# A fixed first expert, rows that carry token and gate, and a dense layer in rank order

### What is the reference?

```python
# attention: B=4, H=8, S=768, D=64, 4 sink keys, window 128
keep = is_sink | in_window
a = softmax(where(keep, q @ k.T / sqrt(D), -1e9))
x = (a @ v) -> [3072, 512]
# experts: E=8, F=1024
logits = x @ w_gate + modality_bias[modality_id]
e_idx = argmax(logits, axis=1)
gate_w = softmax(logits)[arange(N), e_idx]
for e in range(E):
    mask = e_idx == e
    if not mask.any():
        continue
    out[mask] = gate_w[mask, None] * (relu(x[mask] @ w1[e]) @ w2[e])
# dense layer: d_ff=2048
h = out @ w_in
y = (h * clip(h + 3, 0, 6) / 6) @ w_out
```

### Which lines change?

The room test gives expert 0 at least one tile, with or without tokens. Its weights are loaded during attention and split by ScalarE and GpSimd in and behind the gating stage. x_plain is stored during attention. Each row of x_all gets two more columns, token number and gate, which travel through x_sorted; the gate is applied as the expert tile leaves PSUM, and each tile is stored at the rank of its first row in y_ranked, so that the ranks have no gaps. The dense layer takes chunks of 512 ranks with plain loads, and its outputs are scattered to their tokens. The first chunk is loaded anew in each tile step. Both dense weights are loaded after tile 0.

```diff
# SyncE, in attention (store_x(b) waits for its heads)
+                    if i % HALF == 1 and i > HALF:
+                        store_x(i // HALF - 1)
+                    if i == 2:
+                        load_w1(0)
+                        load_w2(0)
# SyncE, behind attention
-            sp.wait_ge(first_known, 1)
-            first_expert = sp.value_load(first[0:1, 0:1], min_val=0, max_val=NE - 1)
-            load_w1(first_expert)
-            load_w2(first_expert)
+            sp.wait_ge(gate_ready, 1)
+            sp.dma_start(gate_plain.rearrange("(p t) o -> p (t o)", p=P), gate[:]).then_inc(gate_stored, 16)
             sp.wait_ge(routed, 1)
...
+            def load_ranked(m, loaded):
+                sp.dma_start(yd[m % 2][:], y_rows[:, m * SUB:(m + 1) * SUB, :]).then_inc(loaded, 16)
...
             sp.wait_ge(scattered, 16 * TILES)
             sp.wait_ge(xe_half, 2)
             load_rows(1)
-            sp.dma_start(w_in_raw[:], w_in_v).then_inc(wd_loaded, 16)
             with sp.Fori(0, ETILES) as k:
                 with sp.If(k < total):
+                    sp.wait_ge(y_stored, k * 16 + 16)
+                    load_ranked(0, yd_first)
                     more = plan_at(sp, 4, k, 0, 1)
...
-                    sp.dma_start(y_rows[:, bass.ds(k * (TE // P), TE // P), :], ye[:]).then_inc(y_stored, 16)
+                    start = sp.value_load(starts[0:1, bass.ds(k, 1)], min_val=0, max_val=N)
+                    sp.dma_start(y_ranked[bass.ds(start, TE), :].rearrange("(r p) m -> p r m", p=P), ye[:]
+                                 ).then_inc(y_stored, 16)
...
                     with sp.If(k < 1):
+                        sp.dma_start(w_in_raw[:], w_in_v).then_inc(wd_loaded, 16)
                         sp.dma_start(w_out_raw[:], w_out_v).then_inc(wd_loaded, 16)
# GpSimd
+            nc.gpsimd.memset(iota_n[:, 0, 0:1], -1.0)
...
+            for j in range(J1):
+                split_w1(j)
+            for j in range(J1):
+                split_w2(j, 0)
             pool.wait_ge(zeroed, 16 * FILLS)
+            pool.wait_ge(gate_ready, 1)
             pool.wait_ge(slots_ready, 1)
...
+                if t == 3 * EARLY:
+                    pool.wait_ge(gate_stored, 16)
+                    pool.wait_ge(first_gates_ready, 1)
+                    for r in range(TE // P):
+                        nc.gpsimd.indirect_dma_start(out=meta_gate[:, r:r + 1], out_offset=None, in_=gate_plain,
...
-            pool.wait_ge(w2_low, W2_BY_DVE)
-            for j in range(W2_BY_DVE, J1):
-                split_w2(j, 0)
...
-            pool.wait_ge(y_stored, total * 16 + 16)
-            pool.sem_inc(y_complete, 1)
-            gather(0)
+            pool.wait_ge(yd_first, total * 16)
+            pool.sem_inc(yd_whole, 1)
...
+            for m in range(N // T2):
+                scatter(m)
# ScalarE, in the gating chunks
+                if i < J1:
+                    nc.scalar.copy(w1_hi[:, :, i * P:(i + 1) * P], w1_raw[:, :, i * P:(i + 1) * P]).then_inc(we_high, 1)
+                elif i < 2 * J1:
+                    nc.scalar.copy(w2_hi[:, i - J1, :], w2_raw[:, i - J1, :]).then_inc(we_high, 1)
# ScalarE, in the expert tiles (the wait in it is the same as before)
                                 if j == 1:
                                     act.wait_ge(w1_loaded, (before + 1) * (16 * KC))
...
-                    nc.scalar.copy(ye[:, 0, :], bank[4][:]).then_inc(y_act, 1)
+                    act.wait_ge(gate_loaded, 16 * (TE // P))
+                    act.wait_ge(meta_ready, k + 1)
+                    nc.scalar.activation(ye[:, 0, 0:DM], bank[4][:], ACT.Copy, scale=meta_gate[:, bass.ds(2 * k, 1)]).then_inc(y_act, 1)
# VectorE, between the one-hot and the counts (moved up from behind the first rows)
+            dve.wait_ge(exp_ready, 1)
+            link(nc.vector.reduce_sum(r_one[:, 2], r_tok[:, 1], AX.X))
+            link(nc.vector.tensor_scalar(r_one[:, 5], r_one[:, 2], 1e-9, None, ALU.add))
+            link(nc.vector.reciprocal(gate[:], r_one[:, 5]))
+            nc.vector.tensor_copy(x_all[:, :, :, DM + 1], gate[:].rearrange("p (b u) -> p b u", b=NB)).then_inc(gate_ready, 1)
# VectorE, at the end of an expert tile
+                    dve.wait_ge(yd_first, k * 16 + 16)
...
+                    nc.vector.tensor_copy(ye[:, :, DM], meta_id[:, bass.ds(2 * k, 2)])
+                    nc.vector.tensor_scalar(ye[:, 1, 0:DM], bank[5][:], meta_gate[:, bass.ds(2 * k + 1, 1)], None, ALU.mult).then_inc(y_dve, 1)
# TensorE, dense input
-                    last = nc.tensor.transpose(turn_bank(m, c)[:, r * P:(r + 1) * P], yg[:, r, c * P:(c + 1) * P], ident[:])
+                    last = nc.tensor.transpose(turn_bank(m, c)[:, r * P:(r + 1) * P], yd[p][:, r, c * P:(c + 1) * P], ident[:])
```

More of the change, by code:

```diff
@@ L68, in attention_to_experts_program @@
         plan = keep("plan", [P, 6 * ETILES + 1], I32)
-        first = keep("first", [P, 1], I32)
-        first_rows = keep("first_rows", [P, TE // P], I32)
+        starts = keep("starts", [P, ETILES], I32)
+        meta_id = keep("meta_id", [P, 2 * ETILES + 2])
+        meta_gate = keep("meta_gate", [P, 2 * ETILES + 2])
+        token_at = keep("token_at", [P, TILES], I32)
+        yd_even = keep("yd_even", [P, SUB, YW])
+        first_rows = keep("first_rows", [P, TE // P], I32)
+        first_gates = keep("first_gates", [P, TE // P], I32)
+        raw = ExitStack()
+        w1_raw = raw.enter_context(nc.sbuf_tensor("w1_raw", [P, KC, F1], F32))
+        w2_raw = raw.enter_context(nc.sbuf_tensor("w2_raw", [P, J1, DM], F32))
+        ye = raw.enter_context(nc.sbuf_tensor("ye", [P, TE // P, YW], F32))
         a = ExitStack()
@@ L188, in sd @@
             return d.enter_context(nc.sbuf_tensor(name, shape, dt))
+        yd_odd = sd("yd_odd", [P, SUB, YW])
+        od = sd("od", [P, SUB, DM])
+        relu3 = sd("relu3", [P, 2, T2])
+        g6 = sd("g6", [P, 2, T2])
+        g_hi = sd("g_hi", [P, 2, T2], F32R)
+        g_lo = sd("g_lo", [P, 2, T2], F32R)
+        sd("below", [P, KC * F1 + J1 * DM + TE // P * YW - SUB * YW - SUB * DM - 8 * T2])
+        yd = (yd_even, yd_odd)
         w_in_lo = sd("w_in_lo", [P, KC, F2], F32R)
@@ L251, in attention_to_experts_program @@
         wg_split = sem("wg_split")
+        wg_step = sem("wg_step")
+        gate_stored = sem("gate_stored")
+        first_gates_ready = sem("first_gates_ready")
+        gate_loaded = sem("gate_loaded")
+        starts_known = sem("starts_known")
         xt_used = sem("xt_used")
@@ L258, in attention_to_experts_program @@
         counted = sem("counted")
-        first_known = sem("first_known")
+        gate_ready = sem("gate_ready")
+        meta_ready = sem("meta_ready")
+        token_ready = sem("token_ready")
         slots_ready = sem("slots_ready")
@@ L291, in attention_to_experts_program @@
         wd_out_low = sem("wd_out_low")
-        yd_first = [sem(f"yd_first{r}") for r in range(SUB)]
-        yd_loaded = sem("yd_loaded")
-        yd_gated = sem("yd_gated")
+        yd_first = sem("yd_first")
+        yd_whole = sem("yd_whole")
+        yd_loaded = [sem("yd_loaded0"), sem("yd_loaded1")]
         yd_turned = sem("yd_turned")
@@ L331, in turn_bank @@
         def turn_bank(m, c):
-            return bank[2 + c] if isinstance(m, int) and m == 0 else bank[2 + c % 2]
+            return bank[(2, 3, 6, 7)[c]] if isinstance(m, int) and m == 0 else bank[2 + c % 2]
         w_in_v = w_in.rearrange("(c p) f -> p c f", p=P)
@@ L376, in zero_rows @@
             def zero_rows(rows, r):
-                sp.dma_start(rows[:, bass.ds(2 * r, 2), :], zeros[:].rearrange("p (r m) -> p r m", r=2)).then_inc(zeroed, 16)
+                w = rows.shape[2]
+                sp.dma_start(rows[:, bass.ds(2 * r, 2), :], zeros[:, 0:2 * w].rearrange("p (r m) -> p r m", r=2)).then_inc(zeroed, 16)
             def fill(r):
-                zero_rows(*((x_rows, r) if r < X_FILLS else (y_rows, r - X_FILLS + N // TE)))
+                zero_rows(*((x_rows, r) if r < X_FILLS else (y_rows, r - X_FILLS)))
             def all_keys_head(n, b, h):
@@ L387, in all_keys_head, with load_w1, load_w2, store_x @@
                 sp.dma_start(a_v[:], v[n, :, :, :]).then_inc(a_loaded, 16)
+            def load_w1(expert):
+                for c in range(KC):
+                    sp.dma_start(w1_raw[:, c, :], w1[expert, c * P:(c + 1) * P, :].rearrange("(o p) f -> p (o f)", o=1)
+                                 ).then_inc(w1_loaded, 16)
+            def load_w2(expert):
+                for j in range(0, J1, 2):
+                    sp.dma_start(w2_raw[:, j:j + 2, :], w2[expert, j * P:(j + 2) * P, :].rearrange(
+                        "(j p) m -> p j m", p=P)).then_inc(w2_loaded, 16)
+            x_tiles = x_plain.rearrange("(b u p) m -> p b u m", p=P, u=BLOCKS)
+            HALF = HB // 2
+            def store_x(b):
+                sp.wait_ge(pair_out, (b + 1) * HALF)
```

(167 more changed lines are left out.)

104 lines of the change are left out of this document (38 added, 66 removed).

### What does the profiler show before the change?

How to read it: one execution, slowest core, us unless ns; L and a number is a source line. 1 busy time by engine, 2 the same in 40 slices (tenths; PEclk the granted TensorE clock), 3 DMA queues, 4 the chain that set the end, 5 groups by cost and what they waited for, 6 DMA issues and landing times.

```text
span 1167.6 us, 17935 instructions
## 1 busy us (share of the span) xinstructions
PE 1099.3 (94%) x6226; PEld 912.5 (78%) x6227; DVE 426.1 (36%) x1054; ACT 386.0 (33%) x754; POOL 127.2 (11%) x155
## 2 busy tenths in 40 slices
PE   6999999945999999999977999999999999999998
PEld 4777777624888998899966887887887887887886
DVE  4545555584122233222336333223323223323222
ACT  3555555513112233211433442222222222222222
POOL 4000000028100012000214231000000100000000
PEclk9999999966999999999998999999999999999999
DMA  7565560537931215111112002001000100000000
GB/s 242 162 204 175 169 207 11 218 106 280 401 114 36 72 36 180 59 49 36 36 62 65 1 20 81 10 1 47 27 1 36 36 0 36 0 0 36 1 1 36
DMA packets 44419, 95.92 MB, mean 82 GB/s; under 512 B 7376, under 2 KB 11472, under 8 KB 43856
## 3 DMA queue, kind: packets, MB, share of 16 engines
q1 hardware_dynamic: 40368, 82.14, 20.9%
q0 software_dynamic: 4000, 13.11, 3.4%
HBM read 54.35 MB, written 40.89 MB: 82 GB/s over the span
## 4 chain that ended last, share of the span: by engine, by line
PE 89%; DVE 3%; DMA 2%; ACT 2%; POOL 1%; issue 1%; POOLq 0%; SPq 0%; DVEq 0%; ACTq 0%
PE banks L1405 21%; PE banks L1391 21%; PE banks L1340 13%; PE banks L1353 12%; PE banks L1205 7%; PE banks L1167 5%; PE banks L1186 5%; DMA w_raw<-in_w 2%; PE banks L1292 1%; PE banks L1328 1%; PE banks L1378 1%; PE banks L1216 1%; DVE g_lo L1134 1%; DVE g L1131 1%; ACT relu L737 1%
## 5 line engine op out<-in xcount | busy, mean ns | idle before, releaser
L1131 DVE SCALAR_TENSOR_TENSOR g<-relu,banks 128x512 f32<-128x512 f32 x96 | 66.1, 688 | 286.1 <-ACT relu L737 286.1
L737 ACT ACTIVATE relu<-banks,three 128x512 f32<-128x512 f32 x96 | 66.1, 689 | 294.2 <-PE banks L1391 294.2
L1405 PE MATMUL banks<-w_out_hi,g_hi 128*128 128x512 f32 x384 | 152.7, 398 | 2.9 <-DVE g_lo L1134 2.9
L1391 PE MATMUL banks<-yt_hi,w_in_hi 128*128 128x512 f32 x384 | 149.5, 389 | 1.5 <-DVE yt_lo L1113 1.5
L1405 PE MATMUL banks<-w_out_lo,g_hi 128*128 128x512 f32 x384 | 149.8, 390 | 0.0
L1405 PE MATMUL banks<-w_out_hi,g_lo 128*128 128x512 f32 x384 | 149.7, 390 | 0.0
L1391 PE MATMUL banks<-yt_hi,w_in_lo 128*128 128x512 f32 x384 | 149.5, 389 | 0.0
L1391 PE MATMUL banks<-yt_lo,w_in_hi 128*128 128x512 f32 x384 | 149.4, 389 | 0.0
L1340 PE MATMUL banks<-xe_hi,w_hi 128*128 128x256 f32 x448 | 128.8, 287 | 6.2 <-DVE xe_lo L1065 4.3
L1340 PE MATMUL banks<-xe_lo,w_hi 128*128 128x256 f32 x448 | 127.7, 285 | 0.0
L1340 PE MATMUL banks<-xe_hi,w_lo 128*128 128x256 f32 x448 | 127.6, 285 | 0.0
(11 more groups left out here) (189 smaller groups left out, 1624.0 us busy)
## 6 DMA issues: line engine op xcount, KB each, us to landing
qk_raw<-in_qk_t SPq DMA_DIRECT2D x16, 778.0 KB, 5.7
w_raw<-in_w SPq DMA_DIRECT2D x24, 512.0 KB, 12.3
x_sorted<-zeros SPq DMA_DIRECT2D x20, 512.0 KB, 7.0
xe<-x_sorted SPq DMA_DIRECT2D x14, 512.0 KB, 4.0
y_sorted<-ye SPq DMA_DIRECT2D x14, 512.0 KB, 3.0
v_raw<-in_v SPq DMA_DIRECT2D x16, 384.0 KB, 8.2
x_plain<-x_all SPq DMA_DIRECT2D x4, 1536.0 KB, 13.0
out_y<-od SPq DMA_DIRECT2D x6, 1024.0 KB, 4.3
```

Source lines behind the costliest of these rows:

```text
L737: nc.scalar.activation(relu3[:, j % 2, :], bank[j % 2][:], ACT.Relu, bias=three[:]).then_inc(f_relu, 1)
L1131: nc.vector.scalar_tensor_tensor(g6[:, j % 2, :], relu3[:, j % 2, :], 6.0, bank[j % 2][:], ALU.min, ALU.mult).then_inc(g6_ready, 1)
L1391: last = nc.tensor.matmul(bank[j % 2][:], w[:, c, j * P:(j + 1) * P], y[:, p, c, :], start=n == 0, stop=n == 3 * KC - 1)
L1405: last = nc.tensor.matmul(bank[4 + r][:], g[:, j % 2, r * P:(r + 1) * P], w[:, j, :], start=j == 0 and n == 0, stop=j == J2 - 1 and n == 2)
```

### What were the times without the change?

| what | value |
|---|---|
| median of three runs | 1170.47 us |
| profiled execution, its time / its span | 1169.48 / 1167.6 us |
| mean granted TensorE clock | 0.974 |
| TensorE (PE) busy | 1099.3 us, 94% |
| VectorE (DVE), ScalarE (ACT), GpSimd (POOL) busy | 426.1, 386.0, 127.2 us |
| chain that ended last | PE 89%, DVE 3%, DMA 2%, ACT 2% |

### What did the forecast say?

TensorE, busy 94% of the span, was taken as the bound, so only its gaps count. 1170.5 - 13 (step to dense layer) - 4 (first tile) + 2.5 (reload 1.5; constants, attention and tail 1) = 1156 us, range 1147 to 1172.

### What happened to the run time?

The kernel now needs 1.7% more time.

The changed kernel took 1190.39 us, the median of four runs (1190.02 to 1190.68), against 1170.38 for the kernel before beside it: a ratio of 1.017, 95% interval 1.0153 to 1.0188. It is 20 us slower. The forecast was 1156, in a range of 1147 to 1172.

A forecast was written before the change was run, and what follows sets the result against it.

The forecast's parts named there:

- The sum: Whole kernel: 1170.5 - 13 - 4 + 2.5 = 1156 us.
- the wait for the reload: After tile 0: 8 MB of dense weights go out ahead of the first-chunk load tile 1 needs; 1.5 us lost.
- the step to the dense layer: Experts to dense layer: turns start at 605.7 us, first product near 610.7 instead of 623.52; about 13 us less.
- the first tile: Routing with first expert tile: weight load and splits leave the path, second tile's turn moves from 303.09 to about 299; 4 us less.
- the tail: End of the kernel, counted together with constants and attention: 1 us lost.
- The rival: First expert tile: expert 0 without tokens runs empty, ScalarE waits for weights, some 40 us lost, about 1195; slower given 0.22.

### Why was the prediction wrong?

**The main cause.** The change makes every expert tile wait until the first dense chunk has been loaded anew, and in tile 1 this reload stands in full DMA queues behind what is left of some 13 MB of weights, rows and results. It takes 23.95 us from issue to landing, where the median of such loads is 5.4; VectorE waits 13.4 us for it, TensorE 11.9, and TensorE then goes on at a granted clock of 0.50. With the first two reloads left out the kernel took 1175.23 us instead of 1190.39: 15.2 of the 20 us by which it had become slower.

The sum had promised 14.5 us less, and the two profiled executions lie 21.3 us apart the other way. Of these 35.8 us, 12.5 are the wait for the reload (1.5 forecast, 14.0 read from the stores of tiles 1 and 2), 10.6 the step to the dense layer (a gain of 13 forecast, 2.4 measured), 3.4 the first tile (4 and 0.6), and the rest the tail, the first dense products and the handing over from tile to tile (1 forecast with constants and attention, 10.2 measured).

**Right: the gain at the first tile, as far as it went.** The prediction said that the weights no longer matter there, that the scatters of the tokens do, and that the turn of the second tile would move from 303.1 us to about 299. It moved to 298.1. That it came so close is in part luck: the scatters began at 255.5 us, where 257.5 was forecast, and from the end of the last one to the turn it took 6.4 us, where 5.5 was allowed. But TensorE now waits 4.4 us for the second tile's rows, and its next twelve matmuls take 4.61 us instead of about 2.8. So 2.0 of the 5.0 us reach the end of tile 0 on TensorE (304.69 against 306.74; 303.97 + 2.77 before), and the store of tile 0 is issued only 0.6 earlier.

**Mis-sized: the wait of tile 1 for the reload.** It was in the sum with 1.5 us, as 8 MB of dense weights ahead of one load. The mechanism was right, the size was not: it cost 11.7 us in tile 1 and 2.3 in tile 2. No working was given for 1.5; it fits a queue that is empty at the end of tile 0. In fact 4 MB of the second expert's weights had started at 297.8 us. The change did not bring them forward: the kernel before had issued them at 296.5 us, its store of tile 0 took 9.6 us to land as well, and from 290.3 to 307.8 us its DMA engines already show a busy share of 0.97. What the change did was to put the first dense weight, w_in (308.7 us instead of 290.3), and the reload behind them. The store of tile 0 took 9.51 us, and the reload could be issued only behind it, at 316.8. From 307 to 331 us the DMA engines show a busy share of 1.03 at 382 GB/s. At that rate 4 + 8 + 1 MB with a result and a tile's rows (14.7 million bytes) take 38 us, from 297.8 to 336; the reload landed at 340.7, and tile 1's last product had ended at 328.6. From the reload's issue to its landing the engines moved 8.9 million bytes (370 GB/s over 23.95 us), so by estimate 7.8 million were still ahead of it. Nor is it the grouping of the dense weights: with w_in put back to where it was loaded before, the kernel still took 1187.25 us, because the first tile's reload then waited as well (16.85 us) and the second's still 14.39.

The Trainium skill says in "DMA: Bandwidth & Descriptors", section "Queues, rings and completion order", that on each DMA engine descriptors are consumed in ring order, though a later one may finish its write first. The landings agree with that order: the reload, only 1 MB, lands after both dense weights (issued 308.7 and 309.2, landing 18.6 and 28.9 us later), at 340.7.

**The step whose mechanism failed: the turns of the dense input can start when the last expert tile is done.** The prediction read the gap before the dense layer, from 605.7 to 618.5 us, as the store, the gather and the gating alone, because the chain of waits showed these, and forecast 13 us. In the changed kernel they are off the path, and TensorE still stood idle from 620.8 to 632.4. Its loop runs 19 steps for 14 tiles, and the five empty steps took the time. The kernel before has the same loop; it must have walked its five empty steps during the gather, an inference, since its wait is put down to the gating that ended later. With the loop cut to 14 steps the kernel took 1181.84 us, 8.6 less, and the hole was gone. ScalarE walks its empty steps in 2.34 us in all, with one test around the whole step; TensorE's step reads two values of the plan and tests the tile's size twice. How its 2.3 us per step (11.6 / 5) divide among reads, branches and the fetching of code was not tried.

The Trainium skill, "Runtime: NRT & Kernel Launch", section "Instruction fetch mechanics", says that a taken branch whose target lies outside the fetched window stalls the engine until that page has come. No run here shows the fetches, so whether this is the reason stays open.

**Mis-sized: the tail.** It was put, with constants and attention, at 1 us. The output of the last chunk now leaves in four scatters, one after the other at 1.27 us, the first at 1177.59; from the last twelve products' start to the end it is 13.7 us, against 8.4 before. Of these 5.3 us, 2.4 lie ahead of the last issue and 2.9 behind it. They are read from the two traces; no run took the scatters away.

**Left out: handing over from tile to tile.** A full tile takes 23.9 us (392.76 to 416.66, store to store) instead of 23.7 (379.06 to 402.73). By the program VectorE has more to do between a tile's last product and the next tile's first split; that this is the reason was not tried. Over eleven tiles 2.9 us were lost; this too was read from the traces only, and part of it lies in the tiles at which the expert changes.

**The rival.** The strongest way to be slower was said to be an expert 0 without tokens, at 1195 us. The time came out near that, but not for that reason: both profiles have 14 stores of a tile's result and the same 6226 matmuls, so no empty tile was run.

**Together.** Without the first two reloads and with 14 steps the kernel took 1166.99 us, 0.9981 of the kernel before (0.9971 to 0.9991). What the change aimed at is there: the first dense product begins 11.3 us earlier than before the change. Tile 0's gain, 3.1 us here, is gone by the last tile. Behind the first dense product 7.7 us are lost again in the profiled executions: 5.2 in the tail and 2.5 in the first dense products (8.45 us from the first of them to the first product with w_out instead of 5.97, at a granted clock of 0.65 instead of 1.00).

### What carries over to other kernels?

A load that a tile must wait for has to be priced with everything that stands in the queues when it is issued, the transfers included that the change does not touch: here 1 MB took 24 us, and 4 MB of what kept the queues full stood at the same place in the profile before. A repeated load that is needed only at the end should not be a condition of every step. And a gap that a chain of waits explains can hide a second cause of about the same length on another engine: before counting the whole gap as gain, ask what each engine has to do in it, its empty loop steps included.

### What did the runs show of the hardware?

The issue of a DMA can itself take long: that of the reload took 12.00 us on SyncE's queue, where later ones took 0.37, with the DMA engines at a busy share of 1.03 and by estimate 7.8 million bytes still to move. Other issues into the same full queues were short (0.61 us at 309.21); what decides it was not tried.

An empty step of TensorE's loop over tiles, two reads of the plan and two tests, cost about 2.3 us (11.6 us for five, gone when the loop had 14 steps), and one of ScalarE's, with a single test, about 0.5 (2.34 for five).

After 11.9 us without matmuls TensorE went on with a granted clock of 0.50, the 1.2 GHz level; behind a wait of 4.4 us twelve matmuls took 4.61 us, at a mean granted clock of 0.58, where they took 2.77 at 1.00 before.
